# A last group of products in two parts, idle products in the last tile, and an output copy on VectorE

## What was changed

In the last of the six groups of `C2`, in every tile, all products of column blocks 0 and 1 are issued before those of block 2; a semaphore of its own, `c2_first`, tells VectorE that the first two are finished, and `X` adds them on that signal and block 2 on the old one. In the last tile alone, a new step `N` runs products whose result nothing reads: 12 before `V`, and 22 between `V` and `O`, each 128x128 by 128x256. The last output of the last tile has two halves of 128 rows; its second half is copied out of PSUM by VectorE, the first still by ScalarE, which issues both stores as before.

```diff
@@ the end of TAIL @@
-    C2.2.2 O.1.0 C1.2.4 C2.2.3 C1.2.5 C2.2.4 C2.2.5 X.2.0 tap.2.0 V.2.0 tap.2.1 tap.2.2 gate.2.0 tap.2.3 M.2.0
-    tap.2.4 gate.2.1 S.2.0 M.2.1 S.2.1 O.2.0
+    C2.2.2 O.1.0 C1.2.4 C2.2.3 C1.2.5 C2.2.4 C2.2.5 X.2.0 tap.2.0 N.2.0 V.2.0 tap.2.1 tap.2.2 gate.2.0 tap.2.3 M.2.0
+    tap.2.4 gate.2.1 S.2.0 M.2.1 S.2.1 N.2.1 O.2.0
...
+KEEP = (12, 22)
+
+LAST = (B - 1, TILES - 1)
@@ ScalarE, O @@
-                    for sc in range(2):
+                    for sc in range(2 - ((b, j) == LAST)):
                         use = RING_USE[(b, "O", j, sc)]
                         need(act, mm_done, ring_filled(use))
                         copy(rows_out[:, sc, :], ps[:, RING + use % 2, 0:DM]).then_inc(ring_free[use % 2], 1)
@@ VectorE, X @@
-                    need(dve, c2_done, since(b, GROUPS * TILES, GROUPS * (j + 1)))
+                    need(dve, c2_first, since(b, TILES, j + 1))
                     nc.vector.tensor_tensor(xf[:, 0:2, HALO:], ps[:, ACC, :].rearrange("p (d t) -> p d t", d=2),
                                             xf[:, 0:2, HALO:], ALU.add).then_inc(x2_done, 1)
+                    need(dve, c2_done, since(b, GROUPS * TILES, GROUPS * (j + 1)))
                     nc.vector.tensor_tensor(xf[:, 2, HALO:], ps[:, ACC + 1, 0:TT], xf[:, 2, HALO:], ALU.add)\
                         .then_inc(x2_done, 1)
@@ VectorE, O @@
+                elif kind == "O" and (b, j) == LAST:
+                    use = RING_USE[(b, "O", j, 1)]
+                    dve.wait_ge(mm_done, ring_filled(use))
+                    nc.vector.tensor_copy(rows_out[:, 1, :], ps[:, RING + use % 2, 0:DM]).then_inc(ring_free[use % 2], 1)
@@ TensorE, C2 @@
-                    for dt in range(DT):
-
-                        hi_terms(*third[dt], g == 0 and dt != 1)
                     ready = RING_USE[(b, "C1", j, g)]
-                    need(pe, ring_free[ready % 2], ring_read(ready))
-                    for dt in range(DT):
-                        ins = lo_terms(*third[dt], g == GROUPS - 1)
-                    ins.then_inc(c2_done, 1)
+                    for dts in (range(2), range(2, DT)) if g == GROUPS - 1 else (range(DT),):
+                        for dt in dts:
+                            hi_terms(*third[dt], g == 0 and dt != 1)
+                        need(pe, ring_free[ready % 2], ring_read(ready))
+                        for dt in dts:
+                            ins = lo_terms(*third[dt], g == GROUPS - 1)
+                        ins.then_inc(c2_done if dts[-1] == DT - 1 else c2_first, 1)
+                elif kind == "N":
+                    for n in range(KEEP[g]):
+                        mm(ps[:, PAIR_BANK[0], 0:TT], wcols("ch1", HI, 0), h1[:, HI, 0, 0:TT], n == 0, n == KEEP[g] - 1)
```

More of the change, by code:

```diff
@@ L277, in build @@
         h1_hi, u_hi = sem("h1_hi"), sem("u_hi")
-        hid_hi, c2_done = sem("hid_hi"), sem("c2_done")
+        hid_hi, c2_first, c2_done = sem("hid_hi"), sem("c2_first"), sem("c2_done")
         x2_done, x2_hi, x2_lo = sem("x2_done"), sem("x2_hi"), sem("x2_lo")
```

## The program it belongs to

```python
# 1: r, k, v, w are (4, 8, 768, 48), u is (8, 48)
for t in range(S):
    cur = einsum('bhd,bhe->bhde', u[None] * kt, vt)
    y[:, :, t] = einsum('bhd,bhde->bhe', rt, state + cur)
    state = wt[:, :, :, None] * state + einsum('bhd,bhe->bhde', kt, vt)
x = y.transpose(0, 2, 1, 3).reshape(B, S, H * D)          # (4, 768, 384)
# 2: w_tok1 (768, 256), w_tok2 (256, 768), w_ch1 (384, 1536), w_ch2 (1536, 384)
h = maximum(x.transpose(0, 2, 1) @ w_tok1, 0) @ w_tok2
u = x + h.transpose(0, 2, 1)
x = u + maximum(u @ w_ch1, 0) @ w_ch2
# 3: w_val (384, 384), conv_w (5, 384), w_out (384, 384); xp is x behind four rows of zeros
gate_pre = sum(conv_w[k] * xp[:, k:k + S, :] for k in range(5))
gate = 1 / (1 + exp(-gate_pre))
out = gate * (x @ w_val) @ w_out
```

## Where the time went without the edit

| What | Value |
|---|---|
| Median of 3 executions | 670.53 us (670.13 to 674.12) |
| The profiled execution, its own time | 670.57 us |
| Span of the profiled execution | 668.8 us |
| TensorE products busy | 618.1 us, 92% of the span |
| VectorE busy | 390.7 us, 58% |
| ScalarE busy | 177.7 us, 27% |
| Share of TensorE in the chain that ended last | 79% |
| Share of VectorE in that chain | 11% |

### One profiled run, no edit

One profiled execution on the slowest core, in us unless ns is written; L12 is line 12 of the kernel. 1 busy time (PEld: TensorE's weight loads), 2 busy tenths in 40 slices (PEclk: granted clock), 3 DMA queues, 4 the chain that ended last, 5 costly groups with the idle time before them and its releaser, 6 DMA issues.

```text
span 668.8 us, 24044 instructions
## 1 busy us (share of the span) xinstructions
PE 618.1 (92%) x11188; PEld 593.7 (89%) x11188; DVE 390.7 (58%) x609; ACT 177.7 (27%) x306; POOL 97.0 (15%) x110
## 2 busy tenths in 40 slices
PE   3588689999998999999998999999999999999995
PEld 2587679989998999999998999999999999999995
DVE  4894495495767284485768285385767152443524
ACT  2113324223232132122232132213222131222313
POOL 2214633303002000303003000403002000000000
PEclk9999989999999999999999999999999999999997
DMA  9811552400301200310400300210000000000000
GB/s 238 253 51 51 165 158 84 120 5 11 123 4 50 82 2 26 83 28 3 116 18 24 109 1 27 58 52 3 2 26 2 25 25 1 1 2 25 2 25 24
DMA packets 13331, 35.27 MB, mean 53 GB/s; under 512 B 1584, under 2 KB 7984, under 8 KB 11888
## 3 DMA queue, kind: packets, MB, share of 16 engines
q1 hardware_dynamic: 9776, 29.01, 15.6%
q10 hardware_dynamic: 3456, 4.72, 2.0%
HBM read 29.01 MB, written 4.72 MB: 50 GB/s over the span
## 4 chain that ended last, share of the span: by engine, by line
PE 79%; DVE 11%; issue 4%; ACT 2%; DMA 2%; POOL 1%; SPq 0%; DVEq 0%; ACTq 0%; POOLq 0%
PE ps L697 79%; DVE gate L670 3%; DVE at L594 2%; DMA w<-in_w_dram 2%; DVE rk L539 2%; DVE hid L619 1%; DVE wp L539 1%; DVE rk_next L539 1%; ACT x2s L429 1%; DVE us L632 1%; POOL st L412 1%; POOL st L415 1%; DVE xf L647 0%; DVE xf L651 0%; ACT hid L488 0%
## 5 line engine op out<-in xcount | busy, mean ns | idle before, releaser
L697 PE MATMUL ps<-us,ch 128*128 128x256 f32 x1296 | 167.1, 283 | 1.4 <-DVE us L632 0.8
L697 PE MATMUL ps<-hid,ch 128*128 128x256 f32 x1296 | 167.1, 283 | 0.0
L697 PEld LDWEIGHTS ps<-us,ch 128*128 128x128 f32 x1296 | 157.1, 188 | 4.8 <-DVE us L632 2.0
L697 PEld LDWEIGHTS ps<-hid,ch 128*128 128x128 f32 x1296 | 157.3, 188 | 1.9 <-issue 0.2
L619 DVE SCALAR_TENSOR_TENSOR hid<-ps,hid 128x512 fp32r<-128x512 f32 x72 | 49.8, 691 | 134.9 <-ACT hid L488 134.9
L488 ACT ACTIVATE hid<-ps 128x512 fp32r<-128x512 f32 x72 | 42.9, 597 | 153.5 <-PE ps L697 153.5
L594 DVE COPY_PREDICATED at<-masks,ps 128x512 f32<-128x512 uint8 (+1 forms) x72 | 65.3, 911 | 23.1 <-PE ps L697 23.1
L670 DVE SCALAR_TENSOR_TENSOR gate<-xf,cw,gate 128x256 f32<-128x256 f32 x144 | 73.1, 555 | 2.9 <-ACT gate L504 2.0
L697 PE MATMUL ps<-rk 48*64 48x32 f32 (+1 forms) x2240 | 48.8, 243 | 12.4 <-issue 8.8
L697 PEld LDWEIGHTS ps<-rk 48*64 48x64 f32 (+1 forms) x2240 | 44.9, 162 | 17.0 <-issue 14.7
L412 POOL TENSOR_TENSOR st<-st,wp 112x192 f32<-112x192 f32 x40 | 25.5, 638 | 207.5 <-ACT ds L429 200.8
(11 more groups left out here) (72 smaller groups left out, 614.1 us busy)
## 6 DMA issues: line engine op xcount, KB each, us to landing
rk<-in_rk_dram SPq DMA_DIRECT2D x7, 896.0 KB, 6.6
vs<-in_v_dram SPq DMA_DIRECT2D x12, 384.0 KB, 7.4
out_dram<-gate ACTq DMA_DIRECT2D x24, 192.0 KB, 3.6
rk_next<-in_rk_dram SPq DMA_DIRECT2D x5, 896.0 KB, 6.1
w<-in_w_dram SPq DMA_DIRECT2D x7, 448.0 KB, 7.9
gate<-in_moe_w_ch_dram SPq DMA_DIRECT2D x6, 384.0 KB, 3.3
xf<-in_moe_w_ch_dram SPq DMA_DIRECT2D x6, 384.0 KB, 3.2
w_next<-in_w_dram SPq DMA_DIRECT2D x5, 448.0 KB, 7.7
```

The costliest lines, as they stand in the source:

```text
L697: return nc.tensor.matmul(out, lhsT, rhs, start=start, stop=stop, skip_group_check=True, **kw)
```

## Timing with the edit

Run time stayed within half a per cent, down by 0.35%.

| | Before | Changed |
|---|---|---|
| Median of 20 executions each | 670.42 us (667.35 to 674.12) | 668.23 us (665.17 to 670.74) |
| Ratio, 95% interval | | 0.9965 (0.9951 to 0.998) |
| Profiled execution, its own time | 670.57 us | 668.23 us |
| Its span | 668.8 us | 666.1 us |

The kernel became faster by 0.35%, 2.3 us of 670.42, with an interval of 1.3 to 3.3 us. The prediction had 666.6 us, a gain of 3.9 us.

The account below looks back on a forecast made before the run. The prediction took one chain of dependent work at the change, in the last tile, as the bound. Savings of 0.7 + 2.8 + 0.4 = 3.9 us turn 670.5 into 666.6 us, range 665.7 to 668.2 us.

Parts of the forecast that it names:

- The path: Last tile: one chain of dependent work bounds the kernel, VectorE's additions, ScalarE's rounding, the tap chain, then the output products.
- Early blocks, 0.7 us: Last tile: finishing blocks 0 and 1 first takes six products out of the path to the first addition, saving 0.7 us.
- eleven other tiles: Tiles other than the last: the early blocks change nothing that TensorE waits for.
- The clock, 2.8 us: Last 18 output products: without the long idle stretch the clock stays up, 6.10 less 3.29 us, saving 2.8 us.
- The copy on VectorE, 0.4 us: Last output: ScalarE's queue issues the first store during the second copy, taking one of two issues (0.85 us together) off.
- The first twelve products: Before the w_val products: they fill the 1.60 us gap and may delay those by some 0.4 us, covered by the taps.
- The rival: Before the output products: idle products do not hold the clock or run past 659.1 us; 670.6 to 671 us, chance unstated.

## Review

### Why the prediction was right, and which term was too large

The change made the kernel 2.3 us faster, 0.9965 of before (0.9951 to 0.998), and the main cause is the 22 idle products before the last output products: with them the granted clock reads 1.00 there and the 18 products take 3.43 us, without them it falls to 0.50 and they take 4.8 to 6.1 us. With the idle products alone taken out of the changed kernel, the time went back to 670.37 us, 1.0007 of before. The time, 668.23 us, meets the upper end of the range of 665.7 to 668.2 us only when it is rounded as the range is, and is far from its centre of 666.6 us. The direction and the mechanism were right; the gain of 3.9 us was too large by 1.6 us, and as the interval of the ratio reaches to 669.1 us, that the time still meets the range is in part luck.

- **The path.** The prediction took one chain in the last tile as the bound: first addition, copies, taps, gate, output products, store. The chain of the changed kernel has the same links, and with the early blocks its output products started 0.70 us earlier, counted from the last 36 products with w_ch2.
- **Early blocks, 0.7 us.** Two kernels that differ in them alone, with the clock held in both, end 0.69 us apart. In the eleven other tiles they changed nothing that shows, as the prediction said.
- **The clock, 2.8 us.** This is the term that was most mis-sized. The prediction took 6.10 us from one profile of the kernel before and subtracted 3.29 us, the same products in the tile before. They took 3.43 us, and in that pair of profiles the clock came to 2.67 us. But the same kernel profiled three more times took 4.96, 6.07 and 4.78 us, because in two of them the clock fell later against the start of the output products (0.4 us before and 1.3 us after it, not 0.7 and 0.9 us before) and came back before they ended. The mean of the four, 5.48 us, less 3.43 is 2.05 us. One profile could not show that it had caught the long outcome.
- **The copy on VectorE, 0.4 us.** It is worth nothing: with both copies given back to ScalarE the time from the last 36 products with w_ch2 to the end was 18.66 us, against 18.73. The step that failed is that the first store is issued only after both copies. The prediction put it at half of the 0.85 us of two issues. The row that it used had the first of the two issues at 665.91 us, at the very start of the second copy, so there was nothing to gain; and VectorE's copy took 0.56 us where ScalarE's took 0.49.
- **The first twelve products.** With the 22 in place they fill a gap that had no effect: without them the output products took 3.41 us and the same stretch 18.68 us. The prediction had them hold up the w_val products by some 0.4 us behind the cover of the tap chain. That was right too: those products began 0.35 us later with them (5.63 against 5.28 us after the start of the last 36 products with w_ch2), and the output products at the same time.

The sum by these measurements is 0.69 + 2.05 - 0.07 = 2.7 us, inside the measured 1.3 to 3.3 us. It depends on the share of long outcomes: with none it would be 2.1 us (4.78 and 4.96 us against 3.43), with nothing else 3.3 us, and four profiles cannot tell the share. The profiles of all kernels begin their first product with h and w_tok2 anywhere from 96.4 to 102.6 us and agree within 0.9 us from there to the last 36 products with w_ch2; this spread of 6 us hides such differences in the times of whole executions. The idle products alone, added to the kernel before, gave 0.9990 of it (0.9972 to 1.0009), and the early blocks alone 1.0002 (0.9986 to 1.0018): what each part is worth is shown by profiles, not by these times.

The rival, that the idle products fail or run past the point at which the output products may start, is a matter of their number. With 10 the clock fell although only 2.12 us were idle, and the output products took 4.93 us in that profile, as without any. With 36 they stood in the way for 0.69 us. The 22 have room on one side: in a kernel with 14, and taps that begin earlier, 1.29 us of idle time left the clock at 1.00.

The Trainium skill, "TensorE: Matmul & The Clock Gate", Part 1, says that "the default state is throttled, and activity releases the throttle". The traces here agree in kind: in the eight profiles with 2.12 us or more of idle time before the output products the clock fell from 1.00 to 0.50 in that stretch or within 1.4 us behind it, and in the six with 1.29 us or less it did not fall there.

### What to carry to other kernels

Where one engine waits near the end for a short chain on others, price its next products at both levels of the granted clock, and take more than one profile before you write down what the low level costs: here the same wait cost 1.4 to 1.5 us or 2.6 to 2.7 us. Cheap products that nothing reads can hold the clock, if they end just before the real ones may start; sweep their number in both directions and drop those before gaps that have no effect. Before a copy is moved to free a queue, look at when the queue's first issue starts, since it may run beside the copy already.

### What the runs showed of the hardware that was not expected

- The clock can fall after the gap is over. With ten idle products and 2.12 us idle it still read 1.00 in the last microsecond before the output products and fell in the microsecond in which they began. In the second profile of the kernel before, too, it read 1.00 for the first microsecond of them and 0.50 in the third.
- The same program with the same idle stretch of 3.58 us had the output products in 4.78, 4.96, 6.07 and 6.10 us. In the two longer ones the clock had fallen 0.7 and 0.9 us before them, in the others 0.4 us before or 1.3 us after their start.
- When the last tile's taps were begun earlier, a VectorE instruction with two inputs from SBUF took 0.98 us instead of 0.47 while GpSimd did a subtraction of 0.75 us beside it. The Trainium skill, "GPSIMD Engine Reference", section "1. Specifications", names the SBUF interfaces as shared with VectorE, with contention for "DVE instructions in a 2-port perf mode or with two SBUF inputs"; this trace agrees, with 0.51 us lost beside a 0.75 us instruction, seen once in this tile.
